# RWKV mixing with a gated MLP: output heads swap sides by chunk, gate-weight transposes move to slots 2 to 5 and 7, and early loads wait for each other

**Profiler page.** The page is one execution under the profiler, slowest core; times in us unless marked ns, Lnnn a source line. Parts: engine busy times, 40 slices in busy tenths (PEclk is TensorE's granted clock), DMA queues, the critical chain, the costliest instruction groups (busy, mean ns, idle before and its releaser), DMA issues.

```text
span 376.7 us, 11220 instructions
## 1 busy us (share of the span) xinstructions
PE 359.4 (95%) x4909; PEld 334.9 (89%) x4909; DVE 236.2 (63%) x399; ACT 180.3 (48%) x310; POOL 73.8 (20%) x113
## 2 busy tenths in 40 slices
PE   8888898999988999999999999999999999999996
PEld 6766787888866889999899999999999999999996
DVE  5887578688886688675453679788953116752111
ACT  3755367577575457611240681388738003753000
POOL 6860102102000000000000026039600001851000
PEclk9998599999999999999999999999999999999999
DMA  7699704224340110200000040050000111000011
GB/s 237 221 266 274 187 3 108 53 60 111 66 117 6 34 25 11 75 2 0 0 2 0 2 167 3 14 217 2 0 2 0 44 42 42 2 0 2 21 58 48
DMA packets 27776, 23.73 MB, mean 63 GB/s; under 512 B 15696, under 2 KB 25296, under 8 KB 27728
## 3 DMA queue, kind: packets, MB, share of 16 engines
q1 hardware_dynamic: 27312, 23.02, 21.4%
q10 hardware_dynamic: 416, 0.00, 0.1%
HBM read 18.29 MB, written 2.36 MB: 55 GB/s over the span
## 4 chain that ended last, share of the span: by engine, by line
PE 89%; issue 4%; ACT 3%; DVE 2%; DMA 1%; ACTq 0%; POOL 0%; DVEq 0%; POOLq 0%
PE ps L1287 22%; PE ps L1289 21%; PE ps L1288 21%; PE ps L1277 9%; PE ps L1201 5%; PE ps L1224 3%; PE ps L1248 2%; PE ps L1206 2%; PE ps L1235 2%; DMA ucol<-in_u_dram 1%; PE ps L1211 1%; PE ps L1256 1%; ACT yT L732 1%; ACT tok_k L824 1%; ACT kU L684 0%
## 5 line engine op out<-in xcount | busy, mean ns | idle before, releaser
L660 POOL TENSOR_TENSOR sq_f<-sq_f 128x384 f32<-128x384 f32 x32 | 33.8, 1071 | 74.9 <-ACT sq_f L802 74.8
L1277 PEld LDWEIGHTS ps<-r,kT 48*64 48x64 f32 x1920 | 33.0, 137 | 11.8 <-issue 9.1
L1277 PE MATMUL ps<-r,kT 48*64 48x32 f32 x1920 | 37.4, 222 | 3.9 <-issue 3.7
L1096 DVE TENSOR_TENSOR ot<-ps,ee 128x384 f32<-128x384 f32 x12 | 6.7, 557 | 54.6 <-PE ps L1289 54.6
L1081 DVE TENSOR_TENSOR sq_l<-sq_f,sq_h 128x384 fp32r<-128x384 f32 x32 | 27.7, 864 | 10.4 <-ACT sq_h L807 10.4
L1288 PE MATMUL ps<-xk_l,wk_h 128*128 128x384 f32 x96 | 32.2, 335 | 0.0
L1289 PE MATMUL ps<-xk_h,wk_l 128*128 128x384 f32 x96 | 32.2, 335 | 0.0
L1287 PE MATMUL ps<-xk_h,wk_h 128*128 128x384 f32 x96 | 32.2, 335 | 0.0
L1289 PE MATMUL ps<-wv_h,sq_l 128*128 128x384 f32 x96 | 32.1, 334 | 0.0
L1287 PE MATMUL ps<-wv_h,sq_h 128*128 128x384 f32 x96 | 32.1, 334 | 0.0
L1288 PE MATMUL ps<-wv_l,sq_h 128*128 128x384 f32 x96 | 32.1, 334 | 0.0
(11 more groups left out here) (158 smaller groups left out, 905.9 us busy)
## 6 DMA issues: line engine op xcount, KB each, us to landing
vt<-in_v_dram SPq DMA_DIRECT2D x32, 72.0 KB, 4.3
sgn<-in_moe_w_sg_dram SPq DMA_DIRECT2D x6, 384.0 KB, 4.8
out_dram<-ot SPq DMA_DIRECT2D x12, 192.0 KB, 1.9
raw_w<-in_w_dram SPq DMA_DIRECT2D x7, 288.0 KB, 6.1
raw_k<-in_k_dram SPq DMA_DIRECT2D x7, 288.0 KB, 5.8
raw_r<-in_r_dram SPq DMA_DIRECT2D x7, 288.0 KB, 6.2
xT<-yT SPq DMA_DIRECT2D x12, 144.0 KB
win_raw<-in_moe_w_in_dram SPq DMA_DIRECT2D x3, 512.0 KB, 7.3
```

Of the source, the lines that this page charges most:

```text
L660: nc.gpsimd.tensor_tensor(t, t, t, ALU.mult).then_inc(k_sq, 1)
L1277: ins = nc.tensor.matmul(to[CHUNK[g], (x * C + c) * cols:(x * C + c + 1) * cols], kU[lo:hi, s] if l == 0 else kT[q % 4][lo:hi, s], rU[lo:h ...
```

**Old kernel.**

| what | value |
|---|---|
| median of three runs | 379.66 us |
| profiled execution | 378.42 us, span 376.7 us |
| PE busy | 359.4 us, 95% of the span |
| PEld (weight load) busy | 334.9 us, 89% |
| DVE busy | 236.2 us, 63% |
| ACT busy | 180.3 us, 48% |
| DMA | 23.73 MB, mean 63 GB/s |

**Reference program.**

```python
# B=2, H=8, S=768, D=48: per token t of each head
y[t]  = r[t] @ (state + (u * k[t]) outer v[t])
state = w[t][:, None] * state + k[t] outer v[t]
# x = y with heads side by side: (2, 768, 384)
h = gelu_tanh(x @ w_in)                      # 384 -> 1024
u_, v_ = h[..., :512], h[..., 512:]
v_n = layernorm(v_) * g_ln
v_s = w_sg @ v_n + b_sg[:, None]             # 768 x 768 over tokens
x = x + (u_ * v_s) @ w_out
xk, xr = mu * x + (1 - mu) * x_shifted_by_one_token   # mu_k, mu_r
out = sigmoid(xr @ w_r) * (relu(xk @ w_k)**2 @ w_v)
```

**Patch.** The output of each 64-token chunk of y goes to the half of the partitions given by (head + chunk) modulo 2, instead of by the head alone, in both products; so the store of a head's rows is done in two parts, even chunks from one half of the partitions and odd chunks from the other, in runs of 64 tokens. Five of the six gate-weight transposes move from slots 7 to 15 into slots 2 to 5, and the sixth into slot 7. There they take part in the alternation of PSUM banks of the fill. The splits of w_in's second half move from slots 4, 5 and 13/14 to 7, 9 and 11/13. The order of loads changes: gate tiles come earlier and w_in later, and `landed` makes SyncE wait until a load has arrived before it issues the next one.

```diff
@@ -85,19 +85,19 @@
 
     FILL = {0: [("level", 0, 0), ("w", 1)],
             1: [("level", 0, 1), ("k", 1), ("r", 1)],
-            2: [("level", 0, 2), ("w", 2), ("level", 1, 0), ("k", 2)],
-            3: [("level", 0, 3), ("level", 1, 1), ("r", 2)],
-            4: [("level", 0, 4), ("w", 3), ("level", 1, 2), ("level", 2, 0), ("k", 3)],
-            5: [("level", 0, 5), ("level", 1, 3), ("r", 3), ("level", 2, 1)]}
+            2: [("level", 0, 2), ("w", 2), ("level", 1, 0), ("k", 2), ("sg", 0)],
+            3: [("level", 0, 3), ("level", 1, 1), ("r", 2), ("sg", 1)],
+            4: [("level", 0, 4), ("w", 3), ("level", 1, 2), ("sg", 2), ("level", 2, 0), ("k", 3)],
+            5: [("level", 0, 5), ("level", 1, 3), ("r", 3), ("sg", 3), ("level", 2, 1), ("sg", 4)]}
     ACT_FILL = {0: [("w", 1), ("row", 2, "w")],
                 1: [("k", 1), ("r", 1), ("row", 2, "k")],
-                2: [("w", 2), ("row", 2, "r"), ("k", 2), ("row", 3, "w")],
-                3: [("r", 2), ("row", 3, "k")],
-                4: [("w", 3), ("row", 3, "r"), ("k", 3), ("high", 4), ("row", 4, "w")],
-                5: [("row", 4, "k"), ("r", 3), ("high", 5), ("row", 4, "r")]}
+                2: [("w", 2), ("row", 2, "r"), ("k", 2), ("row", 3, "w"), ("sg", 0)],
+                3: [("r", 2), ("sg", 1), ("row", 3, "k")],
+                4: [("w", 3), ("row", 3, "r"), ("sg", 2), ("k", 3), ("row", 4, "w")],
+                5: [("row", 4, "k"), ("r", 3), ("sg", 3), ("row", 4, "r"), ("sg", 4)]}
     WARM = {(0, 2): 2, (0, 3): 1, (0, 4): 1, (0, 5): 1, (1, 0): 1, (1, 1): 1, (1, 2): 1, (1, 3): 1,
             (2, 0): 1, (2, 1): 1, **{(q, 1): 2 for q in range(3, NP)}}
-    GATE = {7: [("sg", 0)], 9: [("sg", 1)], 11: [("sg", 2)], 13: [("sg", 3)], 14: [("sg", 4)], 15: [("sg", 5)]}
+    GATE = {7: [("sg", 5)]}
     EARLY_FIRST = {18: [("V", 0, 4)], 20: [("U", 0, 3)]}
     EARLY_DENSE = {16: [("V", 0, 0), ("V", 0, 1)], 17: [("V", 0, 2), ("V", 0, 3)], 18: [("V", 0, 5)],
                    19: [("U", 0, 0), ("U", 0, 1), ("U", 0, 2)], 20: [("U", 0, 4), ("U", 0, 5)],
@@ -107,7 +107,7 @@
                 20: [("kt", 7), ("wm", 7), ("vn", 3), ("U", 0, 3), ("vn", 4), ("sy", 7), ("U", 0, 4), ("vn", 5), ("U", 0, 5)],
                 21: [("y", 7), ("U", 0, 6), ("U", 0, 7), ("high", 21)]}
     FIRST_TURNS = [("k", 0), ("r", 0), ("w", 0)]
-    FILL_TURNS = [job for slot in FILL for job in FILL[slot] if job[0] in ("k", "w", "r")]
+    FILL_TURNS = [job for slot in FILL for job in FILL[slot] if job[0] in ("k", "w", "r", "sg")]
     TURNS = FIRST_TURNS + [job for slot in range(SLOTS) for job in side_jobs(slot)
                            if job[0] in ("k", "w", "r", "kt", "sg")]
     turn_at = {job: n for n, job in enumerate(TURNS)}
@@ -145,10 +145,10 @@
     def join_at(q, l):
         return JOINS.index((q, l)) + 1
 
-    HIGH_SLOTS = {("inv", 0): 4, ("inv", 1): 5, ("inv", 2): 13, ("inu", 0): 14, ("inu", 1): 15, ("inu", 2): 16,
+    HIGH_SLOTS = {("inv", 0): 7, ("inv", 1): 9, ("inv", 2): 11, ("inu", 0): 14, ("inu", 1): 15, ("inu", 2): 16,
                   ("sg", 0): 8, ("sg", 1): 10, ("sg", 2): 12, ("sg", 3): 15, ("sg", 4): 16, ("sg", 5): 17,
                   ("out", 0): 21, ("out", 1): 21, ("out", 2): 21}
-    LOW_SLOTS = {("inv", 0): 4, ("inv", 1): 5, ("inv", 2): 14, ("inu", 0): 16, ("inu", 1): 17, ("inu", 2): 17,
+    LOW_SLOTS = {("inv", 0): 7, ("inv", 1): 9, ("inv", 2): 13, ("inu", 0): 16, ("inu", 1): 17, ("inu", 2): 17,
                  ("sg", 0): 18, ("sg", 1): 18, ("sg", 2): 19, ("sg", 3): 20, ("sg", 4): 20, ("sg", 5): 21,
                  ("out", 0): 21, ("out", 1): 21, ("out", 2): 21}
     HIGH_LIST = sorted(HIGH_SLOTS, key=HIGH_SLOTS.get)
@@ -169,7 +169,7 @@
         return found
 
     def stored_at(q):
-        return 16 * sum(len(segments(n)) for n in range(q + 1))
+        return 32 * sum(len(segments(n)) for n in range(q + 1))
 
     per_batch = {"V": C, "U": FT * 2, "G": FT * 2, "O": MT * 2, "K": KT * 2, "R": C, "P": C}
     GROUPS = []
@@ -434,6 +434,9 @@
 
             return t.ap().rearrange("p (x c d) -> p c x d", x=2, c=C)
 
+        def by_chunk(t):
+            return t.rearrange("d (c two t) -> d c two t", two=2, t=CH)
+
         def in_rows(t):
 
             return t.rearrange("p c (x d) -> p c x d", x=2)[:, :, :, 0:D]
@@ -444,6 +447,12 @@
 
         HEADS = [(0, D), (64, 64 + D)]
         CHUNK = [slice(0, CH), slice(CH, P)]
+
+        def rows_of(x, n):
+
+
+            side = (x + n) % 2
+            return slice(64 * side, 64 * side + D)
 
         def by_parity(t):
 
@@ -500,10 +509,11 @@
                 elif q > RAWS:
                     sp.wait_ge(rows_laid, max(row_at(x, q - RAWS) for x in "krw"))
                 for kind, src in (("w", w), ("k", k), ("r", r)) if q else (("k", k), ("r", r), ("w", w)):
-                    to, landed = (raw[(q - 1) % RAWS][kind][:, :], raw_in[(q - 1) % RAWS][kind]) if q else (
+                    to, signal = (raw[(q - 1) % RAWS][kind][:, :], raw_in[(q - 1) % RAWS][kind]) if q else (
                         flat(tok[0][kind])[:, 0:2 * C * D], tok_in[kind])
                     sp.dma_start(to.rearrange("p (x n) -> p x n", x=2),
-                                 src[b, 2 * p:2 * p + 2].rearrange("x (p c) d -> p x (c d)", p=P)).then_inc(landed, 16)
+                                 src[b, 2 * p:2 * p + 2].rearrange("x (p c) d -> p x (c d)", p=P)).then_inc(signal, 16)
+                return signal, 16 * ((q - 1) // RAWS + 1)
 
             def load_v(q):
                 b, p = q // PPB, q % PPB
@@ -516,16 +526,25 @@
                         sp.dma_start(vt[q % 4][CHUNK[g], g, :, 64 * x:64 * x + D],
                                      v[b, 2 * p + x].rearrange("(c g p) d -> g p c d", g=2, p=CH)[g]
                                      ).then_inc(v_in[q % 4], 16)
+                return v_in[q % 4], 64 * (q // 4 + 1)
 
             def store_y(q):
                 sp.wait_ge(y_copied, q + 1)
                 for src, m, dst, n in segments(q):
-                    sp.dma_start(xT[q // PPB][dst:dst + n, m, :], yT[src:src + n, :]).then_inc(yt_stored, 16)
+                    for odd in range(2):
+                        here = src if not odd else (src + 64) % P
+                        sp.dma_start(by_chunk(xT[q // PPB][dst:dst + n, m, :])[:, :, odd],
+                                     by_chunk(yT[here:here + n, :])[:, :, odd]).then_inc(yt_stored, 16)
 
             def load_sg(t):
                 if t >= RING:
                     sp.wait_ge(turned, turn_at[("sg", t - RING)] + 1)
                 sp.dma_start(sgn[:, t % RING, :], w_sg[t * P:(t + 1) * P, :]).then_inc(sg_in[t], 16)
+                return sg_in[t], 16
+
+            def landed(load):
+
+                sp.wait_ge(*load)
 
             def load_win(m):
                 sp.dma_start(win_raw[:, m, :], w_in[m * P:(m + 1) * P, :]).then_inc(win_in[m], 16)
@@ -541,28 +560,29 @@
             load_pair(0)
             load_pair(1)
             load_pair(2)
-            load_pair(3)
+            landed(load_sg(0))
+            landed(load_pair(3))
+            load_sg(1)
+            landed(load_sg(2))
+            landed(load_v(0))
+            landed(load_pair(4))
+            load_sg(3)
+            landed(load_v(1))
+            load_sg(4)
+            landed(load_sg(5))
+            landed(load_pair(5))
             load_win(0)
-            load_v(0)
-            load_win(1)
-            load_pair(4)
-            load_sg(0)
-            load_v(1)
-            load_pair(5)
-            load_sg(1)
-            load_win(2)
             load_v(2)
             load_pair(6)
-            load_sg(2)
+            load_win(1)
             load_v(3)
             load_pair(7)
+            load_win(2)
             for q in range(NP):
                 store_y(q)
                 if q + 4 < NP:
                     load_v(q + 4)
-                if q < RING:
-                    load_sg(RING + q)
-                if q == RING:
+                if q == 3:
                     load_last_of_mlp()
             sp.wait_ge(turned, turn_at[("r", NP - 1)] + 1)
             sp.dma_start(bbc[:, :], b_sg.rearrange("(a s) -> a s", a=1).broadcast_to([P, S])).then_inc(bias_in, 16)
@@ -1231,8 +1251,8 @@
                 pe.wait_ge(states, q + 1)
                 pe.wait_ge(masked, level_at(q, LEVELS - 1) + 1)
                 for n in range(NCH):
-                    for x, (lo, hi) in enumerate(((0, 64), (64, ROWS))):
-                        ins = nc.tensor.matmul(ybanks[lo:hi, n % 2, n // 2 * CH:(n // 2 + 1) * CH],
+                    for x, (lo, hi) in enumerate(HEADS):
+                        ins = nc.tensor.matmul(ybanks[rows_of(x, n), n % 2, n // 2 * CH:(n // 2 + 1) * CH],
                                                vt[q % 4][CHUNK[n % 2], n % 2, n // 2, lo:hi],
                                                aT[q % 4][CHUNK[n % 2], x, n // 2, :], start=(n < 2), stop=False,
```

(2 more changed lines are left out.)

**Outcome.** The edit cost 2.3% of the run time.

Four executions of the changed kernel have a median of 386.06 us (384.61 to 388.89), beside 380.39 us for the kernel before in the same comparison: ratio 1.0228, with a 95% interval of 1.0181 to 1.0275. The change made the kernel slower, where 373.3 us had been forecast. Executions over 1.5% above the fastest of their kernel are left out of the ratios here, and of the means unless a sentence says that all are counted, while the medians are of all.

What follows compares the result with a forecast made beforehand. The prediction took TensorE to bound the slots once the pipeline is full. It summed 379.7 - 4.8 - 4.3 + 3.5 - 1.5 + 1 = 373.6 us, but predicted 373.3 us, range 366 to 379.5.

Steps and rivals of the forecast that it cites:

- The loads: Fill, gate tiles: issues waiting for landings idle the DMA engines, the fifth tile comes late in slot 5; charged 1 us.
- The clock: Stretch after the fill: denser TensorE work may keep its granted clock up; counted as 1.5 us gained.
- The transposes: Five gate transposes leave slots 9 to 15, saving 4.3 us, and return in slots 2 to 5, charged 3.5 us.
- The rival that the forecast named: Slots 4 and 5: ScalarE's row copy waits for a pair's late load, holding copies behind it; about 383 us.
- The sides: State product of y: reaching all four array quarters saves 0.6 us for each of eight pairs, 4.8 us on TensorE's path.
- The strongest way to the other side: ScalarE's late row copy stalls slots 4 and 5 for 6 us, clock low through slot 7; slower by over 2%: 0.07.

**Why the forecast was wrong.**

**The main cause of the measured outcome is that SyncE waits for loads to land before it issues the next.** With those waits taken out of the changed kernel and nothing else, it took 379.7 us instead of 386.1, and its ratio to the kernel before fell from 1.0228 (1.0181 to 1.0275) to 1.001 (0.9949 to 1.0071). In the changed kernel's chain of waits, the time from 12.9 to 39.7 us is loads and SyncE alone, one load issued when the one before has landed; TensorE stood still for 2.4 and 2.3 us for the fourth and fifth gate tile, and its first transpose of k started at 42.7 us against 37.1 before (38.9 without the waits for landings). That is 5.6 of the 6.1 us by which the profiled span grew.

**The loads (forecast: a charge of 1 us). Wrong, and the step that failed.** The forecast saw that the fifth tile would come "about when TensorE wants it". It counted six waits for landings, where the diff has eight, and did not add up the string: the six loads on the chain cost 2.4 to 4.0 us each from their last issue to landing, with SyncE's issues between them. That sum ends at 39.7 us, where TensorE, running ahead of the old schedule, had finished the fourth pair's r by 31.7 us. TensorE's direct waits were 4.7 us, and without the waits for landings the kernel was 6.4 us faster (386.1 to 379.7), against the 1 us charged. (The forecast's terms add up to 373.6 us; it gives 373.3 and no reason for the difference.) The Trainium skill, "DMA: Bandwidth & Descriptors", section "Anatomy of one DMA — SWDGE (gpsimd) path", gives a fixed cost of about 2.0 us per DMA, mostly completion, for DMAs issued by GpSimd. These were issued by SyncE and no run here separates the fixed part; each load on the chain took 2.4 to 4.0 us.

**The clock (forecast: 1.5 us regained). Wrong in sign, and the larger term by the rough split into half clock and rest.** Span times (1 - mean granted clock) was 8.3 us before and 19.8 us after, 11.5 us lost. TensorE ran at the 1.2 GHz level from 34 to 52 us, behind its standstill of 31.7 to 34.1 us, and in three later stretches of 6 to 8 us. Without the waits for landings this cost was 13.2 us. So 6.6 us of the 11.5 went with the waits and 4.9 stayed, for which no cause was found. The forecast's reason was a denser TensorE in slots 2 to 5. In the changed kernel the clock was indeed full up to 32 us, where the kernel before fell at 27; but with the same transposes and no waits for landings it was at the 1.2 GHz level for most of 28 to 32 us, behind a gap of 1.2 us. So the added work alone did not keep the clock up.

**The transposes (forecast: 4.3 us out, 3.5 us back). The charge was too high where no tile was waited for.** Without the waits for landings, and with all five in slots 2 to 5, the first transpose of k started 1.8 us later than in the kernel before (38.9 against 37.1 us, one execution of each). In the changed kernel the fourth pair's r transpose came early (30.9 us against 32.4), but that is owed to the waits for landings: without them it started at 34.5. And moving the transposes ahead made slot 5 depend on tiles, and moving only the last three back (slots 7, 9 and 11) did not save the kernel: 383.5 us, with TensorE waiting 6.2 us in slot 8 for ScalarE's copy of y, which stood behind the split of a w_in piece that landed at 51.8 us. The rival that the forecast named, ScalarE held by a late load, is what happened there, with another load than the one it named.

**The sides (forecast: 4.8 us saved, all on TensorE's path). The rate was right, the path was not.** The 42 matmuls took 0.82 us instead of 1.38. The Trainium skill, "TensorEngine Tiling (Array Packing)", section "Key Properties", says that different tiles can execute weight loads and matmuls in parallel; the trace agrees, with 20 ns for each matmul instead of 33. But the sides alone gave 379.6 us, ratio 1.0024 (0.9976 to 1.0072). A part of the reason is that the next transpose of k waits for ScalarE's copy of y, and that wait grew from at most 0.2 us to 0.4 to 0.7 us, 1.1 us in three slots. The product was not the only thing that ended there last: ScalarE stood right behind it. What took the rest of the gain is not shown. In the changed kernel ScalarE had no gate copy to make in that slot, the wait was 0.2 to 0.3 us, and the gain stayed: 364.9 us outside the half clock, against 368.5 with only the sides undone, so 3.6 us of the 4.8.

**The strongest way to the other side, 383 us,** was ScalarE held by a late load of rows, with slots 4 and 5 standing still for 6 us and a low clock through slot 7. It had the kind of mechanism right: a late load, slot 5 standing still, a low clock up to 52 us. But it was TensorE itself that waited, and for gate tiles. The forecast priced it at 383 us and yet ended its range at 379.5, and it gave 7% to a kernel slower by over 2%, as this one is (ratio 1.0228).

What stays open: with no waits for landings the changed kernel still spends 13.2 us on half clock against 8.3 before, and this eats the 3.6 us that the rest gained (368.4 to 364.8). Its stretches in the profiled execution follow gaps of TensorE, but not every gap has one: the kernel before had a gap of 1.6 us at 64 us and kept its clock. What decides this was not found. No run has the transposes, the order of loads or the moved splits alone, so their shares are not known; without the waits for landings all parts together came out at nothing (ratio 1.001). Nor was the clock's share of one wait settled by filling the waits with idle matmuls, as those runs scattered from 382.7 to 391.6 us.

**What to carry to other kernels.**

When a load is made to wait for another's landing, write down the whole string from the first issue to the last landing, one measured landing time per link, and hold its end against the moment at which the consumer wants the data in the new schedule, not in the old one. A standstill of the matmul engine is to be priced with what the clock does afterwards: here 4.7 us of waiting and 6.6 us of half clock (by the rough split) went away together when the waits for landings did. And before a shorter job is counted as a gain, look at which engine stands second at the next wait.

**What the runs showed of the hardware.**

- Faster single loads and a slower whole: with waits between loads a gate tile landed in 3.8 us (median), without them in 6.9 us, and the kernel with the slow landings was the faster one by about 2% (ratios 1.001 and 1.0228 to the kernel before).
- In a stream that is 95% busy, half-clock stretches of 6 to 18 us followed gaps of 1.2 to 2.4 us in the changed kernel, while in the kernel before a gap of 1.6 us at 64 us had none. The mean granted clock of one kernel varied from run to run: 0.943 to 0.986 over nineteen runs of the kernel before, with times of 388.6 down to 376.0 us.
- Matmuls with 48 rows, 48 columns and 64 moving columns went from 33 to 20 ns each when they reached all four quarters of the array in turn instead of two.
